# Key-value products of two heads: one 128x96 matmul in place of two 48x48 ones

**Trace summary.** One profiled execution on the slowest core, in us unless ns is written; L12 is line 12 of the kernel. 1 busy time (PEld: TensorE's weight loads), 2 busy tenths in 40 slices (PEclk: granted clock), 3 DMA queues, 4 the chain that ended last, 5 costly groups with the idle time before them and its releaser, 6 DMA issues.

```text
span 929.6 us, 13243 instructions
## 1 busy us (share of the span) xinstructions
PE 894.3 (96%) x4786; PEld 737.5 (79%) x4786; DVE 666.1 (72%) x813; ACT 632.3 (68%) x821; POOL 277.8 (30%) x202
## 2 busy tenths in 40 slices
PE   4799999999999999999999998999999999999996
PEld 3577788888888888888888886888888888888884
DVE  7866656655655566565344799889899889889883
ACT  5566665556555655655577796888787888887881
POOL 3455500000010000000055487235344244353223
PEclk9699999999999999999999998999999999999999
DMA  6434313212211211110233221001001001000001
GB/s 190 117 96 133 103 35 97 58 35 62 59 35 36 85 55 49 58 37 1 69 102 88 83 68 35 1 35 34 0 34 34 23 11 34 34 0 0 34 0 38
DMA packets 27513, 48.72 MB, mean 52 GB/s; under 512 B 5312, under 2 KB 8384, under 8 KB 27456
## 3 DMA queue, kind: packets, MB, share of 16 engines
q1 hardware_dynamic: 27456, 48.00, 17.3%
HBM read 36.18 MB, written 9.44 MB: 49 GB/s over the span
## 4 chain that ended last, share of the span: by engine, by line
PE 79%; DVE 8%; ACT 5%; issue 4%; POOL 3%; POOLq 0%; DMA 0%; SPq 0%; DVEq 0%; ACTq 0%
PE acc L1121 18%; PE acc L1165 18%; PE h_pair L1104 17%; PE at_pair L1143 10%; PE h_pair L1143 10%; PE at_pair L1044 2%; DVE growth L838 2%; PE at_pair L1063 2%; PE at_pair L1058 2%; DVE g L909 1%; POOL g_lo L548 1%; POOL w_lo L527 1%; ACT t L656 1%; ACT t L653 1%; DVE guess L856 1%
## 5 line engine op out<-in xcount | busy, mean ns | idle before, releaser
L548 POOL TENSOR_TENSOR g_lo<-g,g_hi 128x1024 fp32r<-128x1024 f32 x48 | 116.7, 2432 | 222.9 <-DVE t L938 218.4
L909 DVE SCALAR_TENSOR_TENSOR g<-h_pair,t 128x512 f32<-128x512 f32 x96 | 66.4, 691 | 142.1 <-ACT t L656 141.9
L653 ACT ACTIVATE t<-h_pair,half 128x512 f32<-128x512 f32 x96 | 66.0, 688 | 101.1 <-PE h_pair L1104 99.9
L1104 PE MATMUL h_pair<-x_hi,w_hi 128*128 128x512 f32 x288 | 113.6, 394 | 2.8 <-DVE x_lo L902 2.5
L507 POOL TENSOR_TENSOR k_s<-k_in,growth 128x512 f32<-128x512 f32 x22 | 29.0, 1316 | 289.0 <-DVE growth L838 288.2
L1165 PE MATMUL acc<-g_hi,w_hi 128*128 128x512 f32 x288 | 112.5, 390 | 1.9 <-POOL g_lo L548 1.9
L1104 PE MATMUL h_pair<-x_hi,w_lo 128*128 128x512 f32 x288 | 112.9, 392 | 0.0
L1104 PE MATMUL h_pair<-x_lo,w_hi 128*128 128x512 f32 x288 | 112.8, 392 | 0.0
L1165 PE MATMUL acc<-g_lo,w_hi 128*128 128x512 f32 x288 | 112.1, 389 | 0.0
L1165 PE MATMUL acc<-g_hi,w_lo 128*128 128x512 f32 x288 | 112.1, 389 | 0.0
L1121 PE MATMUL acc<-g_hi,w_hi 128*128 128x512 f32 x264 | 107.5, 407 | 0.0
(11 more groups left out here) (142 smaller groups left out, 2053.9 us busy)
## 6 DMA issues: line engine op xcount, KB each, us to landing
w_raw<-w SPq DMA_DIRECT2D x32, 384.0 KB, 3.4
f_in<-fC SPq DMA_DIRECT2D x48, 96.0 KB, 2.9
k_in<-kC SPq DMA_DIRECT2D x48, 96.0 KB, 2.4
q_in<-qC SPq DMA_DIRECT2D x48, 96.0 KB, 2.3
mlp_out<-o_sb SPq DMA_DIRECT2D x18, 256.0 KB, 3.3
x_raw<-mlp_out SPq DMA_DIRECT2D x6, 768.0 KB, 4.4
outT<-o_sb SPq DMA_DIRECT2D x18, 256.0 KB, 2.0
v_in<-vC SPq DMA_DIRECT2D x22, 192.0 KB, 2.5
```

The lines of the kernel that those rows point to most:

```text
L548: nc.gpsimd.tensor_tensor(g2_lo[r][:, :, :], g2[r][:, :, :], g2_hi[r][:, :, :].bitcast(F32), ALU.subtract).then_inc(lo2_ready, 1)
L653: nc.scalar.activation(t1[n % 2][:, :], h1[n % 2], ACT.Relu, scale=0.5, bias=half[:, :]).then_inc(relu1_ready, 1)
L909: nc.vector.scalar_tensor_tensor(out=g1[n % 2][:, :], in0=h1[n % 2], scalar=1.0, in1=t1[n % 2][:, :], op0=ALU.max, op1=ALU.min).then_inc(g ...
L1104: mm = nc.tensor.matmul(h1[n % 2], w[:, at:at + P], x[:, kt, cols], start=(kt == 0 and j == 0), stop=(kt == KT - 1 and j == 2))
```

**Old kernel.**

- time, median of 3 runs: 930.15 us (929.96 to 931.32)
- profiled execution, its time and its span: 931.32 us, 929.6 us
- granted TensorE clock, mean: 0.985 of full speed
- TensorE matmul busy: 894.3 us, 96%, 4786 records
- VectorE busy: 666.1 us, 72%
- ScalarE busy: 632.3 us, 68%
- GpSimd busy: 277.8 us, 30%

**Task.**

```
# attention with a decaying state: 4 batches, 8 heads, 768 steps, head size 48
f = 1 / (1 + exp(-f_logit))
for t in range(768):
    state = f[:, :, t, :, None] * state + einsum('bhd,bhe->bhde', k[:, :, t], v[:, :, t])
    y[:, :, t] = einsum('bhd,bhde->bhe', q[:, :, t], state)
x = y, as 3072 tokens x 384
# first MLP, w_in 384x2048, w_out 2048x384
h = x @ w_in
x = where(h >= 1, h, where(h <= -1, 0, (h + 1)**2 / 4)) @ w_out
# second MLP, same sizes
h = x @ w_in
P = a0 + a1*h + a2*h**2 + a3*h**3
Q = 1 + |b0|*|h| + |b1|*h**2
return (P / (Q + 1e-6)) @ w_out
```

**Modification.**

`deltas` makes one matmul for each batch in place of one for each batch and head. Its stationary operand is the whole 128 columns of the transposed keys of both heads, and its moving operand the 96 columns of values of both heads. The result, 128 rows x 96 columns for each batch, holds the products of each head with its own values and, besides, those of each head's keys with the other's values, which nothing reads. `states` picks the blocks of each head with a stride of 96 columns, and adds 64 rows where it added 48; the 16 rows more are zero.

```diff
@@ def states(i)
                 for h in range(2):
-                    at = slice(HS * h, HS * h + DH)
-                    term = misc_at(i)[at, 0:BATCH * DH].rearrange("p (b e) -> p b e", e=DH)
+                    at = slice(HS * h, HS * h + HS)
+                    term = misc_at(i)[at, 0:BATCH * 2 * DH].rearrange("p (b h e) -> p b h e", h=2, e=DH)[:, :, h, :]
                     total = state[r][at, :, HS * h:HS * h + DH]
                     nc.vector.tensor_tensor(total, total, term, ALU.add).then_inc(delta_done, 1)
@@ def deltas(i)
                 for b in range(BATCH):
-                    for h in range(2):
-                        keys = k_natural(i)[:, b * CK + HS * h:b * CK + HS * h + DH]
-                        mm = nc.tensor.matmul(misc_at(i)[HS * h:HS * h + DH, b * DH:(b + 1) * DH], keys,
-                                              values(i)[0][:, b, h, :], start=True, stop=True)
+                    mm = nc.tensor.matmul(misc_at(i)[:, b * 2 * DH:(b + 1) * 2 * DH], k_natural(i)[:, b * CK:(b + 1) * CK],
+                                          values(i)[0][:, b, :, :], start=True, stop=True)
                 mm.then_inc(delta_ready, 1)
```

**Outcome.** Run time went up by 0.78%.

The kernel after takes 938.69 us (median of 7 runs, 933.91 to 939.01), the kernel before 930.36 us (7 runs, 926.60 to 931.32). These two medians differ by 8.3 us; the kernel after was also run further, to 22 executions with a median of 937.4 us. The ratio of the two kernels is 1.0078, with a 95% interval of 1.0061 to 1.0093: slower by 7.3 us, between 5.7 and 8.7. The prediction said slower, by 4.8 us; the direction held, and the time lies above its range.

What follows compares the result with a forecast made beforehand. TensorE bounds the kernel; sixteen groups add 4.8 us, less perhaps 0.5 for slack, plus 0.5 for the head, about 4.8 us in sum: 934.9 us predicted, between 932.5 and 936.8.

Steps and rivals of the forecast that it cites:

- What bounds the kernel: From 138 to 216 us TensorE is busy for all 78 us; VectorE's some 30 us of slack hides the add.
- The pairing: Output and old key-value products: two heads writing different halves of the output rows run beside each other, 57 against 122 ns.
- the way to the other side: Key-value products: 48 output rows cheap in themselves, half the loads save up to 0.1 us a group, 929 us; no own chance.
- The size of one group: Merged key-value products: 0.98 x 96/128 = 0.73 us, about 0.28 us more than before, at most 0.33.
- How many groups count: Of 20 groups, sixteen between 51 and 366 us: 16 x 0.3 = 4.8 us, less perhaps 0.5 for slack.
- term for the head: Four groups at half the clock, 0.6 us more each; waits on VectorE's mask absorb the first two; 0.5 us for the others.

Runs made afterwards that it cites:

- heads apart: Kernel before with its eight 48x48 key-value products reordered, four of head 0 first, then four of head 1: 932.70 us, ratio 1.0040.
- half of the values: Kernel after with its four merged products streaming only head 0's 48 value columns in place of 96, add stride 48: 937.33 us, ratio 1.0081.
- pairs that stream 96 columns: Kernel before, its eight products of 48 stationary columns each streaming both heads' 96 value columns, add stride 96: 932.08 us, ratio 1.0041.
- the heads apart and 64 stationary columns: Kernel before, key-value products ordered head 0 first, then head 1, stationary operands widened from 48 to 64 by zero columns: 935.27 us, ratio 1.0052.

**Why the prediction was right in direction and wrong in size.**

**The main cause.** The kernel became slower by 7.3 us (5.7 to 8.7) because a matmul with 128 stationary columns runs alone, where two with 48 ran beside each other, and its pace is set by its stationary operand and not by what it streams. In each item of the attention the key-value products went from 0.46 to 0.92 us of TensorE, and began 0.10 us later; the period from one item to the next grew by 0.54 us, from 20.59 to 21.13 us. Twelve items lie where TensorE is never idle, and 12 x 0.54 = 6.5 us; the two profiled spans differ by 6.2 us.

**What bounds the kernel: right.** The forecast took TensorE to be the limit, and VectorE to have room. From 138 us to the end of the attention TensorE is busy all the time before and after, and what its matmuls lose there comes back in the period of an item. The eight small products written in the strided layout of the change, with nothing else changed, took 930.95 us, a ratio of 1.0014 (0.9999 to 1.0030), with adds of 352 ns as before.

**The pairing: right.** It was read from two groups of the trace that stream the same columns, one with 48 output rows and one with 128, at 57 and 122 ns a record. Shown: the same eight 48x48 matmuls in another order, so that neighbours write the same half of the output rows, took 0.67 in place of 0.46 us, and the kernel 932.7 us, 0.40% (0.25 to 0.55) more than the kernel before. This rules out the way to the other side that the forecast named, that the pairing was only apparent and the kernel would take 929 us. The Trainium skill, "TensorEngine Tiling (Array Packing)", section Tiling Modes, says under Key Properties that different tiles can load weights and multiply in parallel; the trace agrees, with a mean of 21 ns between starts for pairs and 45 ns apart.

**The size of one group: the step that failed.** The forecast scaled the 0.98 us of the full-width state products by the columns that stream, 96 of 128, and came to 0.73 us, 0.28 us more than before and at most 0.33. But what took 0.98 us there was not the streaming. In that trace the state products (128 stationary, 128 streamed columns) start 112 ns apart, and the paired output products, which stream as many columns, 109 ns a pair: the two prices are nearly the same there, so that this row could not tell which of them it showed. With 48 columns streamed in place of 96, the merged products took 0.91 us and the kernel 937.3 us, as long as the change. With 112 stationary columns in place of 128 they took 0.80 us. The distance between two starts follows the stationary width: 45 ns for 48 columns and 58 ns for 64 (with 48 streamed, heads apart), 98 ns for 112 and 112 ns for 128. The streaming of 96 columns, measured on paired operands of 48 columns, takes 82 ns. So a merged matmul of 128 stationary and 96 streamed columns goes at the 112 ns of its stationary operand, and the width that was taken away from what streams bought nothing. The merged group runs as 8 records x 112 = 0.90 us where the small one ran as 8 pairs x 45 = 0.36 us, which makes the 0.54 us. That it is the loading of the operand that takes this long is read from the loads, which follow each other at the same 112 ns; as every run changes the stationary columns and the output rows together, none separates the loading from anything else that goes with the width. The Trainium skill, "TensorE: Matmul & The Clock Gate", section "Step-by-step: what each phase is for", says that the time of a weight load grows with its columns; the distances measured here at widths of 48, 64 and 128 agree.

**The start of the group: not in the sum, and no extra cost.** The merged products start 1.01 us after the output products in place of 0.91. The first wide load starts together with its own matmul, after 0.19 us in which no load ran, whereas the narrow one had started 0.11 us early, under the output products. It was the same with 112 columns (1.01 us) and absent in all kernels with operands of 64 columns or fewer (0.91 us). The width of the load by itself is not the reason: behind another wide load, a load of 128 columns does start ahead of its matmul, by 0.03 us right behind the merged group. It is the passage from operands of 48 columns to operands of 128 that costs about 0.10 us, and an item had it before as well, behind the small products: there the last record and the next matmul start 139 ns apart, where the pace was 45. The same is seen the other way round, where 48 columns follow 128: in both kernels the first load of the output products begins with its matmul. Merging moved the passage to the front of the group. The 0.46 us of the small group contain these 0.10 us and the 0.92 us of the merged one don't, so the late start is part of what the slower pace costs the item, and not a further loss. A passage from 48 to 64 columns cost nothing. The Trainium skill, "TensorEngine Tiling (Array Packing)", section Tiling Modes, states that changing the mode, not just the tile, drains the engine; the late load, in the one place before and in the other after, is what that would give, but no run here shows the drain by itself.

**How many groups count: too many.** The forecast charged sixteen items, less 0.5 us, and 0.5 us for the head. Of the sixteen, the first four add 0.14 us together, since the wait for the state falls from 3.6 to 2.2 us and one of 0.6 us for the low part of x goes; only twelve count. This error hid part of the other: 16 x 0.3 = 4.8 us against 12 x 0.54 = 6.5 us. That the forecast came as near as it did is in part luck. Its term for the head is neither confirmed nor refuted: the two profiled executions differ by 0.11 us there, but the granted clock in the head was not the same in them, and the kernel whose merged products streamed half of the values, at the same half clock as before, was 1.22 us behind. Nor do all four groups of the head run at half the clock, as the forecast had it: the first, at 23.5 us, had a granted clock of 1.00 in both.

**The other runs fit the same count.** The distance between two groups grew by 0.25 us with the heads apart, by 0.31 us with pairs that stream 96 columns, by 0.40 us with the heads apart and 64 stationary columns, by 0.43 us with 112 stationary columns, and by 0.54 us with half of the values. Twelve times that is 3.0, 3.7, 4.8, 5.2 and 6.5 us; measured were 0.40%, 0.41%, 0.52%, 0.62% and 0.81% of 929.3 us, which is 3.7, 3.8, 4.8, 5.8 and 7.5 us, in each of them with the count inside the interval.

**What to carry to other kernels.**

Before merging small matmuls into a large one, see whether the small ones run beside each other: compare the distance between starts, not the durations, with a full-width group of the trace. For the merged one take the greater of two prices, that of its stationary columns and that of its streamed columns; a group whose streamed part is short is priced by its stationary operand, and scaling it by what streams goes wrong. A row in which the two prices are nearly equal can't tell which of them it shows. And count only the items where the engine has no idle time to fill.

**What the runs showed of the hardware.**

Fewer instructions did not help: 160 records fewer cost 8 us of TensorE's busy time. For these float32 matmuls at full granted clock the paces of 45, 58, 98 and 112 ns at 48, 64, 112 and 128 stationary columns lie on one line, (112 - 45) / 80 = 0.84 ns a column and some 5 ns a record. What streams, in pairs of narrow operands, took 82 ns at 96 columns and 109 ns at 128, (109 - 82) / 32 = 0.84 ns a column as well. So an operand of 128 columns sets the pace until about 131 columns stream behind it, 128 + (112 - 109) / 0.84 (an estimate from these paces, not run). Two loads for different halves of the output rows ran beside each other as well as the matmuls: the sixteen loads of 48 columns took 0.51 us in pairs and 0.72 us with the heads apart. And neighbours that were meant to be apart still met in part: in the middle of the group with the heads apart, three starts came within 4 to 6 ns of another. That these are records of the second head beside the first is likely, but the trace does not name the head of a record.
